# Attention and two expert layers: plain fp32 score products for the first two query blocks of each head pair, and a reordered opening of the load queue

**Profile.** One profiled execution on the slowest core, in us unless ns is written; L12 is line 12 of the kernel. 1 busy time (PEld: TensorE's weight loads), 2 busy tenths in 40 slices (PEclk: granted clock), 3 DMA queues, 4 the chain that ended last, 5 costly groups with the idle time before them and its releaser, 6 DMA issues.

```text
span 861.8 us, 13820 instructions
## 1 busy us (share of the span) xinstructions
PE 839.3 (97%) x5050; PEld 785.3 (91%) x5051; DVE 418.9 (49%) x1002; ACT 398.5 (46%) x915; POOL 363.4 (42%) x366
## 2 busy tenths in 40 slices
PE   7899999999999999999999999999999999999996
PEld 5788888888999999999999999999998998998985
DVE  5778888887654544444545445455535210211201
ACT  5677787777665534534444544443332111111221
POOL 6666788885665311102201111074411492010285
PEclk9999999999999999999999999999999999999998
DMA  6467788883200211021021022342223354213041
GB/s 203 151 204 236 234 259 265 256 257 98 56 1 1 90 39 56 31 96 36 24 101 56 29 101 65 113 141 65 66 97 99 109 170 136 67 55 123 24 137 42
DMA packets 66334, 94.58 MB, mean 110 GB/s; under 512 B 6662, under 2 KB 42502, under 8 KB 66256
## 3 DMA queue, kind: packets, MB, share of 16 engines
q1 hardware_dynamic: 58016, 78.84, 30.0%
q10 hardware_dynamic: 6480, 10.03, 3.3%
q0 software_dynamic: 1760, 4.72, 1.5%
HBM read 69.82 MB, written 24.27 MB: 109 GB/s over the span
## 4 chain that ended last, share of the span: by engine, by line
PE 80%; DVE 8%; ACT 6%; issue 5%; DMA 1%; POOL 0%; SPq 0%; DVEq 0%; POOLq 0%; ACTq 0%
PE psum L1467 24%; PE psum L1468 24%; PE psum L1469 24%; DVE pr L1063 3%; ACT pth L828 3%; ACT pr L818 2%; DVE ptl L1085 2%; PE psum L1421 2%; PE psum L1394 2%; PE psum L1438 1%; DVE rden L1069 1%; PE psum L1550 1%; DVE xl L1106 1%; PE psum L1534 0%; PE psum L1535 0%
## 5 line engine op out<-in xcount | busy, mean ns | idle before, releaser
L1467 PE MATMUL psum<-xh,winh 128*128 128x384 f32 x384 | 129.1, 336 | 0.0
L1467 PE MATMUL psum<-gh,wouth 128*128 128x384 f32 x384 | 128.3, 334 | 0.2 <-issue 0.2
L1469 PE MATMUL psum<-xh,winl 128*128 128x384 f32 x384 | 128.4, 334 | 0.0
L1468 PE MATMUL psum<-xl,winh 128*128 128x384 f32 x384 | 128.4, 334 | 0.0
L1469 PE MATMUL psum<-gh,woutl 128*128 128x384 f32 x384 | 128.3, 334 | 0.0
L1468 PE MATMUL psum<-gl,wouth 128*128 128x384 f32 x384 | 128.3, 334 | 0.0
L852 ACT ACTIVATE hpos<-psum,minus 128x384 f32<-128x384 f32 x96 | 55.9, 583 | 141.4 <-DVE hclip L1111 141.1
L1116 DVE TENSOR_TENSOR g<-hpos,hsq 128x384 f32<-128x384 f32 x96 | 65.6, 683 | 109.2 <-ACT hsq L854 109.2
L818 ACT ACTIVATE pr<-pr,mmin 128x64 f32<-128x64 f32 (+2 forms) x144 | 81.5, 566 | 47.8 <-DVE mmin L1063 47.7
L649 POOL TENSOR_TENSOR xst<-xst 128x384 f32<-128x384 f32 x24 | 24.6, 1025 | 176.5 <-DMA xst<-rinv_d 176.3
L1217 DVE SCALAR_TENSOR_TENSOR hl<-psum,hh 128x384 fp32r<-128x384 f32 x48 | 26.7, 557 | 139.5 <-ACT hh L905 139.5
(11 more groups left out here) (230 smaller groups left out, 1900.6 us busy)
## 6 DMA issues: line engine op xcount, KB each, us to landing
praw<-moe_w SPq DMA_DIRECT2D x48, 256.0 KB, 2.7
qraw<-q SPq DMA_DIRECT2D x15, 576.0 KB, 5.5
vraw<-vk SPq DMA_DIRECT2D x16, 320.0 KB, 3.1
xh<-yh_d SPq DMA_DIRECT2D x20, 256.0 KB, 4.1
xl<-yl_d SPq DMA_DIRECT2D x20, 256.0 KB, 4.6
kraw<-k SPq DMA_DIRECT2D x16, 288.0 KB, 4.4
c<-cum_d SPq DMA_DIRECT2D x32, 144.0 KB, 4.1
xa_d<-xo SPq DMA_DIRECT2D x16, 288.0 KB, 3.7
```

What stands on the lines that cost most here:

```text
L1467: nc.tensor.matmul(psum_at, ah, bh, start=start, stop=False)
L1468: nc.tensor.matmul(psum_at, ah, bl, start=False, stop=False)
L1469: return nc.tensor.matmul(psum_at, al, bh, start=False, stop=stop)
```

**Timings so far.**

| what | value |
|---|---|
| median of 3 runs | 860.91 us |
| the profiled execution's own time | 863.97 us |
| its span in the profile | 861.8 us |
| TensorE busy, of the span | 839.3 us, 97% |
| VectorE, ScalarE, GpSimd busy | 418.9, 398.5, 363.4 us |
| span 0 to 24.8 us: TensorE busy, granted clock | 19.26 us, 0.93 |
| span 24.8 to 31 us: TensorE busy, granted clock | 4.31 us, 0.75 |
| span 31 to 207 us: TensorE busy, granted clock | 168.31 us, 1.00 |
| TensorE's waits for `ptl` in the first 222 us | 8.5 us in 18 waits, longest 1.9 us |
| the same from 30 to 220 us | 5.4 us in 16 waits, longest 0.5 us |

**Reference program.**

```python
# attention: q, k, v are (4, 8, 576, 64), f is (4, 8, 576)
scores = scale * np.matmul(q, k.transpose(0, 1, 3, 2))
cum = np.cumsum(np.log(np.clip(f, 0.0001, 1.0)), axis=-1)
decay = cum[:, :, :, None] - cum[:, :, None, :]
scores = np.where(causal, -1000000000.0, scores + decay)
attn = np.exp(scores - np.max(scores, axis=-1, keepdims=True))
attn = attn / (np.sum(attn, axis=-1, keepdims=True) + 1e-09)
x = np.matmul(attn, v)                      # laid out as (2304, 512)
# first layer: x @ w_in (2048 wide), a clipped square, @ w_out
# second layer: 8 experts, top-1 router, relu(x @ w1[e]) @ w2[e], times the gate
```

**Modification.** The first two query blocks of every pair are multiplied as plain fp32 tiles (`qf`, `kf`), one product in place of three, so that nothing of them is split; the splits cover the other seven blocks. These blocks and their 128 keys are loaded by themselves ahead of the rest. In the opening, K, V and Q of the first and second pairs are asked for behind the store and the broadcast of the gate sums, the second pair's Q is asked for by the sync queue and no longer by ScalarE's, and the broadcast of the first pair's second head is issued on ScalarE's queue beside the first head's on the sync queue. GpSimd splits V of the first pair between K and Q of the second. ScalarE does one small square root ahead of its first copy.

```diff
+    RAW = 2
-        qh = sb("qh", [P, 2, NB, P], F32R, actx)
-        ql = sb("ql", [P, 2, NB, P], F32R, actx)
+        qf = sb("qf", [P, 2, RAW, P], F32, actx)
+        kf = sb("kf", [P, 2, RAW * D], F32, actx)
+        qh = sb("qh", [P, 2, NB - RAW, P], F32R, actx)
+        ql = sb("ql", [P, 2, NB - RAW, P], F32R, actx)
-        qraw = sb("qraw", [P, NB, P], F32, actx)
+        qraw = sb("qraw", [P, NB - RAW, P], F32, actx)
...
-                sp.dma_start(qraw[:], q[p]).then_inc(q_in, 16)
+                sp.dma_start(qraw[:], q[p, :, RAW:NB, :]).then_inc(q_in, 16)
+            def load_first(p):
+                if p >= 2:
+                    sp.wait_ge(scored, NB * (p - 2) + RAW)
+                sp.dma_start(kf[:, p % 2, :], k[p, :, 0:RAW * D]).then_inc(first_in[p % 2], 16)
+                sp.dma_start(qf[:, p % 2], q[p, :, 0:RAW, :]).then_inc(first_in[p % 2], 16)
...
-                for h in range(2):
+                for h in range(2 if p else 1):
...
+            load_first(0)
             load_k(0)
             load_q(0)
...
             sp.dma_start(cum_d, fc).then_inc(cum_out, 16)
-            load_k(1)
             sp.wait_ge(cum_out, 16)
             load_c(0)
+            load_k(1)
             load_v(0)
+            sp.dma_start(xst[:].rearrange("p a c -> p (a c)")[:, 0:(NB - RAW) * P],
+                         q[1, :, RAW:NB, :].rearrange("p i r -> p (i r)")).then_inc(q1_in, 16)
+            load_first(1)
             load_c(1)
...
                 if i == 5 and p < PAIRS - 2:
+                    load_first(p + 2)
...
-            split_qk(1)
+            split_k(1)
             split_v(0)
+            split_q(1)
...
             nc.scalar.activation(fl, fr, ACT.Ln).then_inc(log_ok, 1)
+            nc.scalar.activation(rsum[0:HEADS, 0, 0:1], fr[:, 0:1], ACT.Sqrt)
             act.wait_ge(k_in, 16)
             nc.scalar.copy(kh[:, 0, :], kraw[:]).then_inc(k_h, 1)
-            act.dma_start(xst[:].rearrange("p a c -> p (a c)"), q[1].rearrange("p i r -> p (i r)")).then_inc(q1_in, 16)
             act.wait_ge(q_in, 16)
             nc.scalar.copy(qh[:, 0], qraw[:]).then_inc(q_h, 1)
+            act.wait_ge(cum_out, 16)
+            act.dma_start(c8[D:P, 0, :], cum_d[1:2, :].to_broadcast([D, S])).then_inc(c_in[0], 16)
...
                 if i == 0:
+                    pe.wait_ge(first_in[p % 2], 32 * (p // 2 + 1))
+                if i == RAW:
                     pe.wait_ge(k_l, p + 1)
                     pe.wait_ge(q_l, p + 1)
...
-                if i < NB - 1:
+                if i < RAW:
+                    nc.tensor.matmul(psum[:, bank, 0:w], qf[:, p % 2, i, :], kf[:, p % 2, 0:w], start=True, stop=False)
+                elif i < NB - 1:
```

More of the change, by code:

```diff
@@ L269, in attention_moe_kernel @@
         c_in = [sem(f"c_in{n}") for n in range(2)]
+        first_in = [sem(f"first_in{n}") for n in range(2)]
         w_in_s = sem("w_in_s"); wo_in_s = sem("wo_in_s")
@@ L579, in _, with split_k @@
                                     pattern=[[-1, P]], channel_multiplier=1).then_inc(const_step, 1)
-            def split_qk(p):
+            def split_k(p):
                 par = p % 2
@@ L592, in split_qk, with split_q @@
                                         ALU.subtract).then_inc(k_l, 1)
-                raw = xst[:].rearrange("p a c -> p (a c)").rearrange("p (i r) -> p i r", r=P) if p == 1 else qraw[:]
+            def split_q(p):
+                par = p % 2
+                raw = qraw[:]
+                if p == 1:
+                    raw = xst[:].rearrange("p a c -> p (a c)")[:, 0:(NB - RAW) * P].rearrange("p (i r) -> p i r", r=P)
                 if p == 1:
@@ L642, in _ @@
             x.then_inc(counts_ok, 1)
-            split_qk(2)
+            split_k(2)
+            split_q(2)
             split_v(1)
@@ L667, in _ @@
                 if p >= 3:
-                    split_qk(p)
+                    split_k(p)
+                    split_q(p)
                 split_v(p)
@@ L1391, in score @@
                 passes = ((qh, kh), (qh, kl), (ql, kh))
-                if i < NB - 1:
+                if i < RAW:
+                    nc.tensor.matmul(psum[:, bank, 0:w], qf[:, p % 2, i, :], kf[:, p % 2, 0:w], start=True, stop=False)
+                elif i < NB - 1:
                     for a, (q_, k_) in enumerate(passes):
-                        nc.tensor.matmul(psum[:, bank, 0:w], q_[:, p % 2, i, :], k_[:, p % 2, 0:w],
+                        nc.tensor.matmul(psum[:, bank, 0:w], q_[:, p % 2, i - RAW, :], k_[:, p % 2, 0:w],
                                          start=a == 0, stop=False)
@@ L1398, in score @@
                         for a, (q_, k_) in enumerate(passes):
-                            nc.tensor.matmul(psum[:, bank + j, 0:w // 2], q_[:, p % 2, i, :],
+                            nc.tensor.matmul(psum[:, bank + j, 0:w // 2], q_[:, p % 2, i - RAW, :],
                                              k_[:, p % 2, j * (w // 2):(j + 1) * (w // 2)],
```

**Forecast.** In steady pairs the chain of waits was taken to run through VectorE and ScalarE, with TensorE waiting for VectorE. Gains of 1.0 + 1.2 + 1.8 = 4.0 us gave 856.9 us, between 853.6 and 859.8 us.

**Outcome.** The kernel now needs 0.5% less time.

The changed kernel took 858.17 us, the median of 14 runs (857.37 to 859.01); the kernel before took 863.16 us beside it (859.67 to 865.05, 14 runs). The medians are 5.0 us apart. The ratio is 0.995, with a 95% interval of 0.9937 to 0.9964; it follows the means (858.2 and 862.5 us), which are 4.3 us apart, because the runs of the kernel before lie in two groups, one under 861 us and one over 863 us. The forecast was 4.0 us off 860.91, or 856.9 us.

A forecast was written before the change was run, and what follows sets the result against it.

The forecast's parts named there:

- the way to lose: Second pair: K asked for 2.5 us later, GpSimd finishes Q late, TensorE stalls up to 4 us: 863 us; slower chance 0.06.
- The opening term: Opening: gate sums' broadcasts on two queues, second head about 0.57 us earlier, less DMA sharing with the store; 1.0 us off.
- The term for VectorE held by GpSimd: End of first pair: VectorE's 2.49 us nine-column operation, read as held by GpSimd's subtraction, meets it less badly; 1.2 us off.
- The term for the later pairs: Steady pairs: TensorE loses 0.25 us of work a pair, mostly becoming longer waits; 0.12 us for each of 15 pairs, 1.8 us.
- a higher clock: End of the first pair: a higher clock may come with the shorter hold of VectorE; no size given.

**Why the prediction was right in sum, and where it was wrong.**

**The time.** I forecast 4.0 us less, 856.9 us; the kernel took 858.17 us beside 863.16 for the kernel before, 5.0 us less by the medians and 4.3 by the means. Direction and size were right to within 1 us. The forecast was a sum of three gains taken as independent (an earlier opening, a shorter hold of VectorE at the end of the first pair, less work for TensorE in the later pairs), and that step was wrong. That the sum came near is in part luck: it left out the need of the opening for the plain products and the price of the clock, and it counted 1.2 us for a hold that was never shown to be worth it.

**The main cause.** The gate sums reach VectorE earlier, and this pays only because TensorE can start the second pair on plain fp32 tiles before GpSimd has split that pair's Q. The new opening with three products in every block gave a ratio of 1.0012 (864.38 us beside 863.73), no gain, and TensorE stood 4.06 us until GpSimd's split was done; the whole change gave 0.995. With the whole change, but the second pair's wait for the split put back ahead of its first block, TensorE stood 3.37 us, the last score operation of the second pair came 2.82 us later, and the kernel took 860.94 us beside 862.60, ratio 0.9989 (0.9972 to 1.0006). That one wait is thus worth most of the gain. The plain products with the old opening gave 0.9988 (861.91 us beside 863.73); there the sums also reached VectorE 1.0 us later than in the kernel before, so how far the plain products need the new opening is not shown. Even with that 1.0 us given back the parts fall short of the whole: 1.8 + 1.0 us for the plain products less 0.65 us for the opening, 2.2 us by the medians, an estimate, against 5.0.

**What I had named as the way to lose.** The prediction said that GpSimd might finish the second pair's Q too late and stall TensorE for up to 4 us. Mechanism and size are those of the opening alone. I failed to see that in the changed kernel the first two blocks need no split at all, which moves the need for it from 16.60 to 19.46 us. GpSimd was done at 19.99, so of the stall 0.62 us was left. I had counted the plain products only as less work. The second pair's K was asked for 1.6 us later (8.36 us in place of 6.76), not the 2.5 I had said, and GpSimd began on it 2.4 us later.

**The opening term: 1.0 us forecast, 1.25 us measured** (VectorE's first score operation at 11.60 us in place of 12.85). I put 0.57 us of it on the second queue. From the issue of the broadcasts to that operation it is 3.80 us in place of 4.10, so that queue can be credited with 0.3 us at most. The other 0.95 us is the store of the sums: from its issue to the issue of the broadcast it took 1.7 us in place of 2.66, with the second pair's K and Q no longer asked for around it. (These two are what moved behind the broadcast; the first pair's V was behind it already.) In the kernel with the old opening and plain products, where that Q was asked for only 0.5 us ahead of the store, it took 3.4 us.

**The term for VectorE held by GpSimd: 1.2 us forecast.** VectorE's nine-column operation at the end of the first pair did go from 2.49 to 0.36 us, and the second pair's last score operation gained 1.65 us beyond the first pair's 1.80. That it is held by GpSimd is borne out in four kernels: it ended at 25.79 us where GpSimd's operation ended at 25.77 (the kernel before), at 26.37 where one ended at 26.34 (the second pair's wait put back), at 22.92 where one ended at 22.89 (the kernel before with one subtraction cut in four), and at 21.86 where one ended at 21.83 (the changed kernel). In the changed kernel's next pairs, where no operation of GpSimd ran on beside it, it took 0.17 us. This agrees with the Trainium skill, page "SBUF — State Buffer", section "🔬 SBUF: two separate sides": against a VectorE operation in a two-port mode, the port pair that the two engines share is locked for a whole instruction, and the one that comes second blocks. But in the kernel before with GpSimd's subtraction cut in four the operation took 0.75 us and the kernel 861.74 us beside 862.60, ratio 0.9993 (0.9974 to 1.0012). So no gain of its own is shown for this term; as a separate summand it stays unproven.

**The term for the later pairs: 0.12 us a pair forecast, 0.11 us measured** (from one pair's last score operation to the next pair's, 12.25 us in place of 12.36; 1.5 us over 14 pairs). TensorE's work fell by about 0.30 us a pair (I had said 0.25, with 0.23 us for either plain product, read from products of a single column; they took 0.19 and 0.14), and its waits for VectorE's low parts rose from 0.34 to 0.54 us. With 0.21 us of TensorE's work put back the period was 12.31 us. But one thing that I had not counted changed beside it: the nine-column operation, held in these pairs too, took 0.60 us before, 0.17 in the changed kernel and 0.66 with the work put back; with GpSimd's split made longer it stayed at 0.17, and the period at 12.25. The last period, in which it took 0.17 us in every kernel, parts the two: 12.34 us before, 12.24 in the changed kernel, 12.30 with the work put back. So TensorE's work pays here without the hold, at about a third of its size; this rests on one period of each kernel. The hold costs something as well: where it came to 1.02 us in the changed kernel, four periods were 12.32 to 12.34 us. The Trainium skill, page "FP8 and Floating Point Precision", section "TensorE Precision Notes", has a true fp32 product make four passes through the array; counted in passes, it would be dearer than three products of the reduced type. In the traces the opposite holds for these sizes: from the start of block 0's products to the next instruction it was 0.19 us where the three took 0.27, and in block 1 (128 columns) 0.14 where the three took 0.37.

**What the sum left out: the clock.** I only said that a higher clock might come with it. While the pairs ran, TensorE was at 1.2 GHz in two spells in the profile of the kernel before (14 to 18 and 27 to 32 us, together 6.8 us) and in one in the changed kernel (21 to 25 us, 3.4 us). At half the clock the 3.4 us between them can cost 1.7 us at most, an estimate from these two lengths. From the first product of the second pair's block 6 to that of its block 7 it took 2.90 us in the second spell before, and 2.01 us at 2.4 GHz after. In the kernel before:

```profile
29.41 0.72 PE L1394 MATMUL psum<-kh,qh 128*128 128x448 f32 x1
...
32.31 0.41 PE L1394 MATMUL psum<-kh,qh 128*128 128x512 f32 x1
```

and in the changed one:

```profile
26.85 0.45 PE L1427 MATMUL psum<-kh,qh 128*128 128x448 f32 x1
...
28.86 0.41 PE L1427 MATMUL psum<-kh,qh 128*128 128x512 f32 x1
```

Over all runs the mean granted clock and the time go together, with exceptions (one run of the kernel before took 862.60 us at 0.997):

```
mean clock   before, 12 of 19 runs of one chip   changed, 11 of 14 runs
0.994        863.57 us (4 runs)                  -
0.996        860.61 us (4 runs)                  858.90 us (6 runs)
0.998        859.69 us (4 runs)                  857.76 us (5 runs)
```

At like clock the difference is 1.7 to 1.9 us (2.0 to 2.1 against the same rows of a second chip, 860.99 us in 5 runs and 859.74 in one); the rest of the 5.0 us goes with runs of the kernel before at 0.991 to 0.995, which the changed kernel never had. The mean is a rough measure, as it also counts the end of the span, where TensorE has no work and the clock is low. That TensorE's waits in the first two pairs make those spells fits the traces of all eight kernels (each has its longest spell during or within some 3 us of such a wait), but no run held the waits fixed and changed the clock, so how much is caused by which wait stays open.

**What to carry to other kernels.**

When a change reorders loads so that one input comes earlier, ask which input comes later for it, and when it is first needed; an early start that needs no preparation of its input can be worth more by moving that need than by the work it saves. Do not add up gains of parts that share a path: here the plain products alone gave a ratio of 0.9988, the new opening alone 1.0012, and both together 0.995. Where TensorE is 97% busy and still waits for another engine once a pair, less work for TensorE pays only in part, here about a third.

**What was unexpected of the hardware.**

Large loads asked for around a small store (72 KB) go with a delay of as much as 1.7 us: from the issue of the store of the sums to the issue of the broadcast behind it, 1.7 us with nothing else asked for within 2 us ahead of it, 2.7 us with the second pair's Q asked for 1.6 us ahead and its K 0.7 us behind it (576 and 288 KB), and 3.4 us with that Q asked for only 0.5 us ahead (448 KB) and K 1.0 us behind.

The kernel before scattered by 6 us from run to run (859.39 to 865.46 in 19 runs), largely in step with its mean granted clock (0.999 to 0.991), and the changed one by 1.6 us. A single run of the kernel before, set beside the changed kernel's median, would thus have shown a gain anywhere from 1 to 7 us.
